# Reordering the first five tiles of a fused attention and two-block kernel, with more score banks at its start

### What is the reference?

```python
# attention: 8 global keys, 96 local keys, ALiBi-like bias
scores = q @ k.T / sqrt(D) - slopes[h] * dist        # dist = rel, or n_local where only global
scores = where(is_global | (0 <= rel < n_local), scores, -1e9)
x = softmax(scores) @ v                              # then (B*S, H*D)
# block 1: SoLU and layer norm, d_ff 1024
h = x @ w_in
s = h * softmax(h)
x = (s - mean(s)) / sqrt(var(s) + 1e-6) * g_ln @ w_out
# block 2: SiLU, d_ff 2048
h = x @ w2_in
out = h * sigmoid(h) @ w2_out
```

### What was edited?

- Tiles 0 and 1 write their eight score pairs to six banks instead of two; those that are borrowed from other stages get a wait at the first use of that stage.
- Tile 0's keys and queries are loaded in halves (each half has two heads of each unit), from two queues; TensorE waits for the first half alone.
- Masks of pairs 0 and 1 of tile 0 stand ahead of VectorE's branch, and both score halves of tile 0 ahead of TensorE's.
- GpSimd clears the first 128 columns of the zeros, and TensorE starts on those. The two whole fp32 products of zeros are gone, and the numbers of the others change.
- GpSimd fills the far part of the bias table in two portions. It takes over normalisations of ScalarE; VectorE takes over the low parts of weights 0 and 1; GpSimd norms tile 1.
- Values of tile 2 are loaded ahead of weights 6 and 7.
- The order of the lists for tiles 0 to 4 is changed on all engines.

Left out of the diff are the later parts of ScalarE's and VectorE's lists, where in the same way the copies, exponentials, masks and splits of tiles 2 to 4 change their order.

```diff
@@ -255,6 +255,7 @@
     turn_ps = bank("turn_ps")
     x1_ps = bank("x1_ps")
     bank_a, bank_b = hidden_ps[:, 0:HALF], hidden_ps[:, BANK:BANK + HALF]
+    early_score_ps = [*score_ps, x_t_ps, x1_ps, hidden_ps[:, 0:BANK], hidden_ps[:, BANK:2 * BANK], *score_ps]
     out_ps = [score_ps[0], score_ps[1], probs_t_ps, x_t_ps, turn_ps, x1_ps]
 
     wide_score_ps = hidden_ps[:, :].rearrange("p (a n) -> p a n", a=2)[:, :, 0:SEQ_HALF]
@@ -269,7 +270,9 @@
     early_loaded = [sem(f"early_loaded{t}") for t in range(WHOLE)]
     next_v_loaded = [sem("next_v_loaded0"), sem("next_v_loaded1")]
     early_probs_done = sem("early_probs_done")
+    first_zeros_made = sem("first_zeros_made")
     zeros_made = sem("zeros_made")
+    first_half_loaded = sem("first_half_loaded")
     dist_made = sem("dist_made")
     first_table_made = sem("first_table_made")
     v_loaded = [sem("v_loaded0"), sem("v_loaded1")]
@@ -409,6 +412,10 @@
         unit, half = unit_and_half(t, p)
         return 2 * unit + half
 
+    def score_bank(t, p):
+
+        return early_score_ps[PAIRS * t + p] if t < 2 else score_ps[p % 2]
+
     def values_of(t, s):
 
         return next_v[s] if t == 1 else v_sb[s]
@@ -504,11 +511,11 @@
         return 2 * (t - WHOLE) + s + 1
 
 
-    ACT_NORMALISES = ((0, 0), (0, 1), (1, 2), (1, 3), (2, 3), (3, 0), (3, 2), (3, 3))
-    POOL_NORMALISES = ((0, 2), (0, 3), (1, 1), (1, 0), (2, 0), (2, 1), (2, 2), (3, 1))
-    ACT_WEIGHTS = (2, 0, 3, 4, 5, 6, 7)
+    ACT_NORMALISES = ((0, 1), (1, 0), (1, 1), (1, 2))
+    POOL_NORMALISES = ((0, 0), (0, 2), (0, 3), (1, 3), (2, 0), (2, 1), (2, 2), (2, 3), (3, 0), (3, 1), (3, 3), (3, 2))
+    ACT_WEIGHTS = (0, 2, 3, 4, 5, 6, 7)
     POOL_WEIGHTS = (1,)
-    POOL_LOWS = (0, 1)
+    POOL_LOWS = ()
 
     def probs_ready(t, p):
 
@@ -534,6 +541,16 @@
             return pool_w_lo_done, POOL_LOWS.index(n) + 1
         return w_lo_done, sum(0 if m in POOL_LOWS else 1 if m < IN_PIECES else 2 for m in range(n + 1))
 
+    def load_first(eng, unit):
+
+
+        rows = slice(unit * DH, unit * DH + DH)
+        for half, loaded in enumerate((first_half_loaded, early_loaded[0])):
+            keys = slice(half * 2 * KEYS, (half + 1) * 2 * KEYS)
+            queries = slice(half * 2 * P, (half + 1) * 2 * P)
+            eng.dma_start(staged_k_raw[rows, keys], k_v[0, unit][:, keys]).then_inc(loaded, 16)
+            eng.dma_start(staged_q_raw[rows, queries], q_v[0, unit][:, queries]).then_inc(loaded, 16)
+
     with nc.Block() as block:
 
         @block.sync
@@ -545,11 +562,9 @@
                     sp.wait_ge(scores_done, PAIRS * (t - 1))
                 keys, queries = raw_of(t, 0)
                 for unit in range(2):
-                    if (t, unit) != (0, 0):
-                        sp.dma_start(keys[unit * DH:unit * DH + DH, :], k_v[t, unit]).then_inc(early_loaded[t], 16)
+                    sp.dma_start(keys[unit * DH:unit * DH + DH, :], k_v[t, unit]).then_inc(early_loaded[t], 16)
                 for unit in range(2):
-                    if (t, unit) != (0, 0):
-                        sp.dma_start(queries[unit * DH:unit * DH + DH, :], q_v[t, unit]).then_inc(early_loaded[t], 16)
+                    sp.dma_start(queries[unit * DH:unit * DH + DH, :], q_v[t, unit]).then_inc(early_loaded[t], 16)
 
             def load_keys_queries(t, s):
 
@@ -599,7 +614,7 @@
                     sp.dma_start(w_out_raw[:, c:c + 2, :], w_out_v[n - IN_PIECES]).then_inc(w_loaded[n], 16)
 
             sp.dma_start(spans_i[:, :], spans).then_inc(spans_loaded, 16)
-            load_early(0)
+            load_first(sp, 1)
             load_early(1)
             load_values(0, 0)
             load_values(0, 1)
@@ -620,11 +635,11 @@
             load_weight(4)
             load_weight(5)
             load_early(3)
+            load_values(2, 0)
+            load_values(2, 1)
             load_weight(6)
             load_weight(7)
             load_early(4)
-            load_values(2, 0)
-            load_values(2, 1)
             load_keys_queries(WHOLE, 0)
             load_wide_x(1)
             load_wide_x(2)
@@ -665,6 +680,7 @@
 
         @block.gpsimd
         def _(pool):
+            nc.gpsimd.memset(x_hi[:, 0:P].bitcast(F32), 0.0).then_inc(first_zeros_made, 1)
             nc.gpsimd.iota(rel_i[:, :], pattern=[[-1, KEYS]], base=BEFORE, channel_multiplier=1).then_inc(iotas_made, 1)
             nc.gpsimd.iota(col_i[:, :], pattern=[[1, KEYS]], base=0, channel_multiplier=0).then_inc(iotas_made, 1)
             nc.gpsimd.memset(identity[:, :], 0.0).then_inc(identity_zero, 1)
@@ -672,7 +688,7 @@
             pool.wait_ge(identity_zero, 2)
             nc.gpsimd.affine_select(out=identity[:, :], in_=identity[:, :], compare_op=ALU.not_equal, fill=1.0,
                                     base=0, pattern=[[-1, P]], channel_multiplier=1).then_inc(identity_made, 1)
-            nc.gpsimd.memset(bias[0][:, :, 0:BEFORE], -BIG / SCALE).then_inc(far_made, 1)
+            nc.gpsimd.memset(bias[0][:, 0:2, 0:BEFORE], -BIG / SCALE).then_inc(far_made, 1)
 
             def split_unit_keys(t, s):
 
@@ -764,6 +780,7 @@
 
             late_steps = [0]
             flag()
+            nc.gpsimd.memset(bias[0][:, 2:HEADS, 0:BEFORE], -BIG / SCALE).then_inc(far_made, 1)
             with pool.If(wide_flag(pool) > 0):
                 nc.gpsimd.iota(wide_rel_i[:, :], pattern=[[-1, SEQ]], base=0, channel_multiplier=1).then_inc(wide_iotas_made, 1)
                 nc.gpsimd.iota(wide_col_i[:, :], pattern=[[1, SEQ]], base=0, channel_multiplier=0).then_inc(wide_iotas_made, 1)
@@ -801,26 +818,29 @@
                 normalise(i + 1, 1)
 
             late_distances()
+            normalise(0, 0)
             late_table(0)
             late_table(1)
+            normalise(0, 2)
+            normalise(0, 3)
+            split_in_high(1)
             late_table(2)
             late_table(3)
-            normalise(0, 2)
-            split_in_high(1)
-            normalise(0, 3)
-            normalise(1, 1)
-            normalise(1, 0)
-            low_w(0)
-            low_w(1)
+            normalise(1, 3)
             normalise(2, 0)
             normalise(2, 1)
             normalise(2, 2)
+            normalise(2, 3)
             rstd(0)
             norm_u(0)
+            normalise(3, 0)
             normalise(3, 1)
+            normalise(3, 3)
+            normalise(3, 2)
+            rstd(1)
+            norm_u(1)
+            normalise(4, 0)
             normalise(4, 1)
-            normalise(4, 0)
-            rstd(1)
             rstd(2)
             for i in range(4, TILES):
                 step(i)
@@ -882,14 +902,20 @@
 
 
                 keys, queries = raw_of(t, 0)
-                if half == 0:
+                if t == 0 and half == 0:
+                    pe.wait_ge(first_half_loaded, 64)
+                elif t == 0 or half == 0:
                     pe.wait_ge(early_loaded[t], 64)
-                after(pe, masked_done, PAIRS * t + 2 * half)
+                if t > 1:
+                    pe.wait_ge(masked_done, PAIRS * t + 2 * half)
+                elif (t, half) == (1, 1):
+                    pe.wait_ge(masked_done, 2)
                 for e in range(2):
                     h = 2 * half + e
                     for unit in range(2):
                         rows = slice(unit * DH, unit * DH + DH)
-                        last = nc.tensor.matmul(score_ps[unit][:, e * KEYS:(e + 1) * KEYS], queries[rows, h * P:(h + 1) * P],
+                        dst = score_bank(t, 2 * half + unit)[:, e * KEYS:(e + 1) * KEYS]
+                        last = nc.tensor.matmul(dst, queries[rows, h * P:(h + 1) * P],
                                                 keys[rows, h * KEYS:(h + 1) * KEYS], start=True, stop=True)
                         if e == 1:
                             last.then_inc(scores_done, 1)
@@ -911,6 +937,8 @@
                     pe.wait_ge(*values_arrival(t, s))
                 if p == 0:
                     after(pe, x_lo_done, t)
+                if (t, p) == (0, 0):
+                    pe.wait_ge(masked_done, 3)
                 pe.wait_ge(probs_t_done, PAIRS * t + p + 1)
                 if p == PAIRS - 1:
                     with pe.If(wide > 0):
@@ -958,6 +986,8 @@
                 if k == 0:
                     pe.wait_ge(x_lo_done, t + 1)
                     after(pe, he_done, t)
+                if t == 0 and k == 0:
+                    pe.wait_ge(masked_done, PAIRS + 2)
                 if t == 0:
                     pe.wait_ge(*w_low(k))
                 for n in range(2):
@@ -988,6 +1018,8 @@
                         pe.wait_ge(*w_low(5 + 2 * r))
                     if r == 0:
                         after(pe, x1_copied, t)
+                    if t == 0 and r == 0:
+                        pe.wait_ge(masked_done, PAIRS)
                 if part is not None:
                     chunks = chunks[2 * part:2 * part + 2]
                 for c in chunks:
@@ -1031,38 +1063,32 @@
```

(183 more changed lines are left out.)

### What does the profiler show before the change?

One profiled execution on the slowest core, in us unless ns is written; L12 is line 12 of the kernel. 1 busy time (PEld: TensorE's weight loads), 2 busy tenths in 40 slices (PEclk: granted clock), 3 DMA queues, 4 the chain that ended last, 5 costly groups with the idle time before them and its releaser, 6 DMA issues.

```text
span 491.5 us, 8017 instructions
## 1 busy us (share of the span) xinstructions
PE 483.5 (98%) x2761; PEld 414.2 (84%) x2761; DVE 302.4 (62%) x731; ACT 269.7 (55%) x598; POOL 224.4 (46%) x293
## 2 busy tenths in 40 slices
PE   8999999999999999999999999999999999999997
PEld 5667888888888878888898999988899998988995
DVE  5788665575675786666565667564565546545542
ACT  4988656576476465645845444455454454344422
POOL 6624207788778788530624422444135431444100
PEclk9999999999999999999999999999999999999999
DMA  8991021633532532302222202220116202220003
GB/s 239 299 260 49 18 66 37 159 82 79 159 101 61 159 105 57 125 0 87 86 87 87 82 6 85 85 87 31 55 65 237 86 4 83 87 85 1 1 1 128
DMA packets 20202, 44.38 MB, mean 90 GB/s; under 512 B 2560, under 2 KB 8128, under 8 KB 20160
## 3 DMA queue, kind: packets, MB, share of 16 engines
q1 hardware_dynamic: 20000, 43.47, 29.4%
q10 hardware_dynamic: 160, 0.37, 0.3%
HBM read 40.69 MB, written 3.15 MB: 89 GB/s over the span
## 4 chain that ended last, share of the span: by engine, by line
PE 68%; POOL 18%; issue 4%; DVE 4%; DMA 3%; ACT 1%; SPq 1%; POOLq 0%; DVEq 0%; ACTq 0%
PE hidden_ps L1162 24%; PE score_ps L1185 9%; POOL k_split L687 6%; PE x_ps L995 6%; POOL probs L714 5%; PE x_t_ps L1185 5%; PE x_ps L1185 5%; PE probs_t_ps L1185 5%; PE turn_ps L1185 4%; PE hidden_ps L950 3%; POOL k_split L685 3%; DVE solu L1738 2%; POOL q_lo L701 2%; DMA w_out_raw<-w_out 2%; PE score_ps L892 2%
## 5 line engine op out<-in xcount | busy, mean ns | idle before, releaser
L853 POOL TENSOR_TENSOR wo_lo<-w_raw,wo_hi 128x512 fp32r<-128x512 f32 x32 | 41.4, 1313 | 145.6 <-ACT wo_hi L1434 145.6
L1446 ACT ACTIVATE act_hi<-mix_c 128x384 fp32r<-128x384 f32 x64 | 33.7, 526 | 96.5 <-DVE mix_c L1827 96.2
L714 POOL TENSOR_SCALAR probs<-probs,exp_inv 128x232 f32<-128x232 f32 x80 | 35.4, 460 | 51.7 <-DVE exp_inv L1597 48.6
L1265 ACT ACTIVATE probs<-logits,low_logit 128x232 f32<-128x232 f32 x96 | 45.5, 478 | 3.4 <-DVE low_logit L1584 2.7
L1827 DVE TENSOR_TENSOR mix_u<-hidden_ps,mix_p 128x384 f32<-128x384 f32 x16 | 8.9, 558 | 57.0 <-PE hidden_ps L1162 57.0
L995 PE MATMUL x_ps<-w_out_hi,u_hi 128*128 128x512 f32 x96 | 40.6, 423 | 0.0
L1832 DVE TENSOR_TENSOR act_lo<-mix_c,act_hi 128x384 fp32r<-128x384 f32 x64 | 36.1, 566 | 6.3 <-ACT mix_c L1447 5.5
L995 PE MATMUL x_ps<-w_out_hi,u_lo 128*128 128x512 f32 x96 | 38.0, 395 | 0.0
L995 PE MATMUL x_ps<-w_out_lo,u_hi 128*128 128x512 f32 x96 | 37.5, 390 | 0.0
L1584 DVE CUSTOM_DVE_ANT_0 logits<-score_ps,bias 128x232 f32<-128x232 f32 x96 | 33.5, 395 | 2.3 <-issue 2.3
L950 PE MATMUL hidden_ps<-w_in_hi,x_hi 128*128 128x512 f32 x80 | 33.1, 414 | 0.0
(11 more groups left out here) (205 smaller groups left out, 1456.4 us busy)
## 6 DMA issues: line engine op xcount, KB each, us to landing
w_raw<-w SPq DMA_DIRECT2D x16, 1024.0 KB, 4.9
v_sb<-v_win SPq DMA_DIRECT2D x22, 224.0 KB
late_k_raw<-k_t SPq DMA_DIRECT2D x16, 232.0 KB, 4.0
k_raw<-k_t SPq DMA_DIRECT2D x14, 232.0 KB, 3.6
out<-out_sb SPq DMA_DIRECT2D x12, 256.0 KB, 2.1
w_in_raw<-w_in SPq DMA_DIRECT2D x4, 512.0 KB, 6.8
w_out_raw<-w_out SPq DMA_DIRECT2D x4, 512.0 KB, 10.5
late_q_raw<-q_t SPq DMA_DIRECT2D x16, 128.0 KB, 3.9
```

The lines of the kernel that those rows point to most:

```text
L714: last = nc.gpsimd.tensor_scalar(probs[p][:, e, :], probs[p][:, e, :], exp_inv[:, p, e:e + 1], 0.0, ALU.mult, ALU.add)
L853: nc.gpsimd.tensor_tensor(wo_lo[j % 2][:, c, :], w2_raw[j % 2][:, c, BANK:2 * BANK], wo_hi[j % 2][:, c, :].bitcast(F32), ALU.subtract).the ...
L1265: last = nc.scalar.activation(probs[p][:, e, :], logits[b][:, e, :], ACT.Exp, scale=-1.0, bias=low_logit[:, b, e:e + 1], accum_out=exp_sum ...
L1446: nc.scalar.activation(act_hi[c][:, :], mix_c[c][:, :], ACT.Silu)
```

### How long did it take before?

| | |
|---|---|
| median of 3 runs | 495.18 us (493.68 to 495.8) |
| the profiled execution | 493.58 us, span 491.5 us |
| TensorE matmul busy | 483.5 us (98%) |
| VectorE, ScalarE, GpSimd busy | 302.4, 269.7, 224.4 us |
| granted TensorE clock | 1.00 |
| by engine in the chain that ended last | TensorE 68%, GpSimd 18%, VectorE 4%, DMA 3% |
| HBM | 40.69 MB read, 3.15 MB written |

### Faster or slower?

The edit saved 0.71% of the run time.

The changed kernel takes 492.06 us (median of 7, 491.45 to 492.91), the kernel before 495.29 us in the same comparison (median of 7, 493.68 to 497.45). The ratio is 0.9929, with a 95% interval of 0.9907 to 0.9952: 0.7% faster.

What follows compares the result with a forecast made beforehand. TensorE was taken to bound the kernel, with savings only in the first 35 us: 0.9 + 0.5 + 1.9 + 0.8 + 1.0 = 5.1 us, against a new 2.3 us wait, net about 2.8, giving 492.4 us (489.6 to 495.5).

Steps and rivals of the forecast that it cites:

- The frame of its sum: Whole kernel: time comes off only in the first 35 us; net about 2.8 us should be carried to the end undiminished.
- the rest of the start is copies and transposes in a chain: Start of the kernel, beyond the listed savings and the new wait: a chain claimed to be hardly shorter than before.
- strongest counter-case: Tiles 1 to 3: loads, transposes, hidden products wait for each other, costing 5 us more than freed; slower by over 0.5%: 0.08.
- first scores sooner: Tile 0's start: first scores wait only for halves of the loads, estimated to be worth 0.9 us.
- wait for the masks gone: Tile 0: its second half is freed from the masks, so TensorE's wait of 0.50 us goes.
- fewer zeros: TensorE's start: whole fp32 products dropped, 1.9 us; nine short ones behind the first scores instead of twelve, 0.8 us.
- shorter wait for ScalarE's copy: TensorE, later in the start: the wait of 1.02 us for a ScalarE copy should go, counted as 1.0 us.
- new wait for tile 1's queries: Tile 1's first scores, ready at about 9 us, expected at about 11.3 for late queries: 2.3 us lost.
- the bound: TensorE bounds the kernel: its records fill 40 to 60 us and most of the later stretches.
- the zeros and the freed scores: Tile 0 on TensorE: separate savings of 1.9 and 0.8 us for dropped zeros, 0.5 us for the mask wait.
- the halves of tile 0: Tile 0's loads: first scores wait for halves instead of the last query load at 5.96 us, worth 0.9 us.

### Why the time came out as predicted, and where the steps were off

The prediction gave 492.4 us (489.6 to 495.5), 2.8 us less than before, and the kernel takes 492.06, 3.2 us less. The size is right. The frame of its sum holds. But its terms come to only 2.0 us in the traces, and it didn't foresee what the medians have on top of that, so that the total came this close is partly luck.

**The main cause.** TensorE starts sooner and multiplies fewer zeros, and the new order of the lists keeps what that saves. In the two traced runs it starts the first scores 0.62 us sooner and spends 2.2 us less on zeros behind them, while its waits from there to 40 us grow by 0.9 us, from 2.4 to 3.3. That is 2.0 us, and tile 4 is entered 1.93 us sooner.

The order is needed because loads set when the work of tiles 0 to 2 can go on. In the changed kernel TensorE does three of four rows of tile 0's hidden products before tile 2's scores, and ScalarE takes weights 4 to 7 behind the copies and exponentials that TensorE waits for. With tile 2's scores put back ahead of the hidden products, and nothing else changed, the kernel took 499.24 us instead of 492.06: TensorE stood 6.96 us for tile 2's queries and ran at a granted clock of 0.50 for over 4 us. With all that is changed but the old lists, it took 498.19 us where the kernel before took 495.44. The prediction passed over the order ("the rest of the start is copies and transposes in a chain"), and called a schedule whose parts wait for each other only its strongest counter-case, at 498 us. That counter-case is what the rest of the change gives with the old order. The new lists with nothing else changed were not run.

The terms of the prediction beside the two traces, in us saved. The zeros are counted behind the first scores, as TensorE's time in them: 5.06 us before, 2.83 after.

| | predicted | traces |
|---|---|---|
| first scores sooner | 0.9 | 0.62 |
| wait for the masks gone | 0.5 | 0.50 |
| fewer zeros (1.9 for the two whole fp32 products, 0.8 for three short ones) | 2.7 | 2.23 |
| shorter wait for ScalarE's copy | 1.0 | 0.54 |
| new wait for tile 1's queries | -2.3 | -1.23 |
| longer wait for tile 2's queries (0.23 to 0.91) | not named | -0.68 |
| sum | 2.8 | 1.98 |

**Right: the bound.** TensorE's records fill the stretch from 40 to 60 us in both kernels, and a gain at the start is carried to the end. In ten of the eleven traces of this case the way from tile 4's first transposes to the end takes 415.7 to 415.9 us, whether the execution took 491 or 500. In the other, of the kernel with tile 0 loaded whole, it takes 416.5.

**Right only together: the zeros and the freed scores.** The two whole products of zeros stood in front of scores that waited for VectorE's masks. With these products alone taken out of the kernel before, the wait grew from 0.50 to 2.22 us, the scores kept their start (10.38 us against 10.62), and the time was 494.82 against 495.44 us, ratio 0.9984 (0.9962 to 1.0006). So the 1.9 us are no saving of their own. A wait of 0.50 us behind the zeros had said it: something else sets the start. In the changed kernel that something is gone too, since the second half of the scores has banks of its own, and there the zeros do come off; the prediction listed the two as if each counted by itself. The zeros also did work. Without them TensorE stood, the granted clock fell to a mean of 0.61 from 10 to 12 us, and the next eight score products took 1.90 us instead of 1.05.

**What makes the front sooner.** The first transposes start 2.1 us sooner, at 11.45 us. They do so with the old lists too: there they start at 11.43. VectorE takes the masks of pairs 0 and 1 back to back and is done with them at 8.86 us instead of 10.56, and the second half of the scores doesn't wait for them. With only two banks, and all else changed, that half stood 1.74 us for the masks and the first transposes came at 14.17 us, later than in the kernel before. That kernel's median was 492.69 us all the same, but its traced run of 493.41 us entered tile 4 no sooner than the kernel before. The four further banks are thus worth 0.6 us by medians, which the intervals don't separate from nothing, and 2.0 by the traced runs.

**Half right: the halves of tile 0.** The first scores were to come 0.9 us sooner, an estimate without a working, and came 0.62 sooner. But with tile 0 loaded whole they started 0.85 us later than in the changed kernel, and the time was 491.48 us, not above the changed kernel's 492.06. SyncE's queue is a likely reason: each issue takes it about 0.6 us, two issues more stand ahead of all later loads, and the first query load of tile 2 is issued at 14.72 us with the halves and at 13.02 without. Its scores start at 25.46 us behind a wait of 0.91 with the halves, and at 24.67 without a wait otherwise. The Trainium skill says in "DMA: Bandwidth & Descriptors", section "Issuing engines are not separate DMA queues", that transfers begun by different engines run on the same 16 engines and interleave. No run here tests it, since ScalarE and SyncE issue tile 0's loads in every kernel.

**Right in kind: the new wait for tile 1.** It was put at 2.3 us with the scores at 11.3; it is 1.23 us with the scores at 10.46. It belongs to the halves: with tile 0 loaded whole, tile 1's scores start at 9.24 us without a wait.

**Not foreseen: part of the gain is a spread that has shrunk.** In the comparison with the kernel that has the old lists, the kernel before ran 30 times. Its 13 runs at a mean clock of 0.999 or more have a median of 494.45 us, the 17 others 496.74, and all together 495.44. So 1.0 us of its median goes with runs in which the clock falls. One such run was traced at 498.18 us: ScalarE stood 1.74 us for weight 6, TensorE 1.85 us for the copy behind it, and the granted clock was 0.50 from 36 to 42 us. A traced run of 494.37 us had the same wait at 1.19 us and kept a clock of 1.00. The changed kernel has the splits of weights 4 and up behind that copy (the first at 35.22 us, the copy at 31.46), its wait there is 0.48 us, and its seven runs all lie between 491.45 and 492.91 us. This fits the medians, which differ by 3.2 us where the two first traces differ by 2.1. That this one wait makes all of the slower runs rests on one trace, and is likely rather than shown.

The 2.8 us of the prediction thus stood between 2.1 and 3.2 because most terms on both sides were too large, and because it lacked the wait for tile 2's queries on one side and the falling clock on the other.

What stays open: how the gain divides between the single moves of the new lists, beyond the one that was put back, and what the new lists bring without the rest.

### What carries over to other kernels?

- Padding that ends in a wait costs nothing, and taking it out alone gains nothing. Look at the row behind it: if that waits for another engine, price the other engine's chain, and count padding and wait as one term that comes off only when the chain gets shorter.
- When work at the start comes sooner, follow it to the next load on its path. A load that doesn't come sooner turns the gain into idle time, and on TensorE idle time can be paid again at half the clock. Put work whose data is there ahead of work that waits for a load, on every engine that takes its list in order.
- Before a kernel is judged by one trace, look at the spread of its runs and their mean clock: a wait that varies with a load (here 1.02, 1.19 and 1.85 us in three traces of one kernel) can be part of the time.

### What did the runs show of the hardware?

A stand of TensorE can be followed by a clock at the lower of its two levels (granted 0.50, which is 1.2 GHz), and the price is then larger than the stand. After 6.96 us of idling eight score products took 1.92 us instead of 1.05. After 2.78 us, with another wait of 1.92 in the middle, the clock was 0.50 from 20 to 30 us. After a wait of 1.85 us it was 0.50 for about 6 us. After one of 1.74 us, with two short ones of 0.27 and 0.23 behind it, it was 0.50 from 12 to 14 us. It stayed at 1.00 behind a wait of 1.23 us in the changed kernel, and behind those of 1.60 and 1.70 us before tile 2's scores in the two further traces of the kernel before. What decides between these cases no run here separates. The Trainium skill, "TensorE: Matmul & The Clock Gate", section "Part 1: The HAM clock gate (the "warmup" mystery)", says that the clock is halved for an engine that has idled and comes back with sustained work; the traces agree: after the 2.78 us, TensorE was busy throughout from 28 us on and the granted clock was 0.97 from 30 to 32 us.

Loads landed later although about as much was asked of the DMA engines. From 8 to 14 us they moved 337 GB/s in the kernel before and 271 in the changed one, at a share of 1.08 and 1.01. The halves of tile 0 go with it: in the changed kernel with tile 0 loaded whole it was 320 GB/s at a share of 1.06, and a query load of tiles 1 and 3 took 6.1 us instead of 7.3. Over all traces, the six with halves lie at 251 to 271 GB/s in that stretch and the five without at 298 to 343. Why more and smaller transfers at the head slow the ones behind them no run here tells.
